# Two-pass attention and two MLPs on one core: the first chunk's weights copied out of PSUM by two engines, and the last piece of G made inside the first iteration

**Profiler page.** One profiled execution on the slowest core, in us unless ns is written; L12 is line 12 of the kernel. 1 busy time (PEld: TensorE's weight loads), 2 busy tenths in 40 slices (PEclk: granted clock), 3 DMA queues, 4 the chain that ended last, 5 costly groups with the idle time before them and its releaser, 6 DMA issues.

```text
span 948.7 us, 12405 instructions
## 1 busy us (share of the span) xinstructions
PE 940.1 (99%) x4500; PEld 766.9 (81%) x4500; DVE 742.6 (78%) x1357; ACT 677.6 (71%) x1312; POOL 24.8 (3%) x43
## 2 busy tenths in 40 slices
PE   8999999999999999999999999999999999999998
PEld 6668887888887888887888887888887888888887
DVE  3678777987878887777887777898778797777774
ACT  4697777777776877776867776877766876767676
POOL 5400000000000000000000000000000000000000
PEclk9999999999999999999999999999999999999999
DMA  9200000000001001000000010000000000100000
GB/s 361 88 1 12 19 6 23 13 11 23 14 10 24 1 22 23 1 23 20 4 22 18 6 23 16 8 22 14 10 23 11 12 21 2 23 21 3 16 11 16
DMA packets 48059, 23.65 MB, mean 25 GB/s; under 512 B 32640, under 2 KB 47488, under 8 KB 47488
## 3 DMA queue, kind: packets, MB, share of 16 engines
q1 hardware_dynamic: 47568, 22.38, 8.4%
q10 hardware_dynamic: 432, 0.51, 0.2%
HBM read 10.60 MB, written 6.39 MB: 18 GB/s over the span
## 4 chain that ended last, share of the span: by engine, by line
PE 95%; ACT 2%; DVE 1%; DMA 1%; issue 0%; SPq 0%; DVEq 0%
PE ps L514 10%; PE ps L534 9%; PE ps L517 9%; PE ps L515 9%; PE ps L538 9%; PE ps L535 9%; PE ps L475 9%; PE ps L473 9%; PE ps L472 9%; PE ps L492 9%; DMA x_t<-x_transposed 1%; PE ps L351 1%; ACT leaky L621 1%; ACT relu_hi L620 1%; PE ps L436 1%; PE ps L361 0%
## 5 line engine op out<-in xcount | busy, mean ns | idle before, releaser
L641 ACT ACTIVATE gelu<-ps 128x512 f32<-128x512 f32 (+1 forms) x400 | 236.0, 590 | 242.9 <-PE ps L538 241.3
L822 DVE TENSOR_TENSOR gelu_lo<-gelu,gelu_hi 128x512 fp32r<-128x512 f32 (+1 forms) x400 | 270.7, 677 | 153.6 <-ACT gelu_hi L642 153.5
L811 DVE TENSOR_TENSOR relu_lo<-leaky,relu_hi 128x512 fp32r<-128x512 f32 (+1 forms) x400 | 271.5, 679 | 18.9 <-ACT leaky L621 5.8
L642 ACT ACTIVATE gelu_hi<-ps 128x512 fp32r<-128x512 f32 (+1 forms) x400 | 234.2, 585 | 0.0
L623 ACT ACTIVATE leaky<-ps 128x512 f32<-128x512 f32 (+1 forms) x379 | 226.6, 598 | 0.0
L809 DVE CAST relu_hi<-leaky 128x512 fp32r<-128x512 f32 (+1 forms) x379 | 155.3, 410 | 9.4 <-ACT leaky L623 9.4
L475 PE MATMUL ps<-relu_lo,w_out_hi 128*128 128x512 f32 (+1 forms) x400 | 155.1, 388 | 1.5 <-DVE relu_lo L811 1.5
L514 PE MATMUL ps<-gelu_hi,w_out_lo 128*128 128x512 f32 (+1 forms) x400 | 154.9, 387 | 0.0
L534 PE MATMUL ps<-y_hi,w_in_lo 128*128 128x512 f32 (+1 forms) x400 | 154.4, 386 | 0.5 <-ACT gelu_hi L642 0.5
L517 PE MATMUL ps<-gelu_lo,w_out_hi 128*128 128x512 f32 (+1 forms) x400 | 154.0, 385 | 0.0
L492 PE MATMUL ps<-a_stack,g_stack 128*128 128x512 f32 (+1 forms) x400 | 153.9, 385 | 0.0
(11 more groups left out here) (112 smaller groups left out, 587.5 us busy)
## 6 DMA issues: line engine op xcount, KB each, us to landing
x_t<-x_transposed SPq DMA_DIRECT2D x5, 960.0 KB, 12.1
a_stack<-hi_t SPq DMA_DIRECT2D x176, 16.0 KB, 1.8
a_stack<-lo_t SPq DMA_DIRECT2D x176, 16.0 KB, 1.8
w_out_sb<-w_out SPq DMA_DIRECT2D x2, 1024.0 KB, 13.3
w_in_sb<-w_in SPq DMA_DIRECT2D x2, 1024.0 KB, 15.0
out_chunks<-out_sb SPq DMA_DIRECT2D x3, 240.0 KB, 2.7
out_chunks<-out_sb SPq DMA_DIRECT2D x3, 224.0 KB, 2.7
out_chunks<-out_sb SPq DMA_DIRECT2D x3, 208.0 KB, 2.7
```

What stands on the lines that cost most here:

```text
L811: nc.vector.tensor_tensor(relu_lo[:, p % DEPTH, 0:w], leaky[:, p % DEPTH, 0:w], relu_hi[:, p % DEPTH, 0:w].bitcast(fp32), ALU.subtract).th ...
L822: nc.vector.tensor_tensor(gelu_lo[:, f % DEPTH, 0:w], gelu[:, f % DEPTH, 0:w], gelu_hi[:, f % DEPTH, 0:w].bitcast(fp32), ALU.subtract).the ...
```

**Old kernel.**

| what | value |
|---|---|
| time, median of 3 | 951.27 us (951.02 to 951.89) |
| profiled execution | 950.82 us, its span 948.7 us |
| PE busy | 940.1 us (99%) |
| DVE busy | 742.6 us (78%) |
| ACT busy | 677.6 us (71%) |
| chain that ended last, shares | PE 95%, ACT 2%, DVE 1%, DMA 1% |
| granted TensorE clock | 0.999 |

**Task.**

```python
def mab(q, kv):
    s = scale * (q @ kv.T)
    s = s - s.max(-1, keepdims=True)
    a = np.exp(s)
    a /= a.sum(-1, keepdims=True) + 1e-09
    return a @ kv
h = mab(inducing, x)                # 32 x 128, over all tokens
x = mab(x, h)                       # 12480 x 128
h1 = x @ moe_w_in;  x = np.maximum(0.01 * h1, h1) @ moe_w_out            # hidden size 2048
h2 = x @ moe2_w_in; x = (h2 / (1 + np.exp(-1.702 * h2))) @ moe2_w_out    # hidden size 2048
```

**Modification.** The four transposes of chunk 0 go to two PSUM banks, two to each, and each pair signals. ScalarE copies the first half of the columns, VectorE the second, between the first and the second piece of `g_stack`. The last piece of G leaves its place before iteration 0: its product comes on TensorE behind the first-layer product of step 3, its rounding on ScalarE in step 4, its split on VectorE in step 5. The scores of chunk 1 move from step 1 to step 2 and to another bank, and first wait for three pieces of `g_stack`. The piece is first used in step 12.

```diff
--- before.py
+++ after.py
@@ -56,7 +56,9 @@
     NORM_AT = ((1, 2),) + tuple((4 * g, 2) for g in range(1, STACKS))
 
 
-    SECOND_S2, SECOND_AT, SECOND_EXP, SECOND_TURN, SECOND_COPY = 1, 2, 3, 9, 10
+    SECOND_S2, SECOND_AT, SECOND_EXP, SECOND_TURN, SECOND_COPY = 2, 2, 3, 9, 10
+
+    G_LAST, G_LAST_HI, G_LAST_SPLIT = 3, 4, 5
 
     WARM_UP = 14
     ALL_CONSTS = 3 + QUARTERS
@@ -152,7 +154,8 @@
         STAT_BANK, HT_BANK = 4, 0
         PEAKS, MASS = slice(0, QUARTERS), slice(256, 257)
 
-        FIRST_BANK, TURN_BANK, G_BANK = (1, 6), (4, 7), (2, 3, 5, 7)
+
+        FIRST_BANK, TURN_BANK, G_BANK = (1, 5), (4, 7), (2, 3, 5, 6)
 
         H2_BANK, Y_BANK, OUT_BANK = (2, 3), (4, 7), (5, 6)
 
@@ -177,7 +180,7 @@
         ht_folded, ht_ready = sem("ht_folded"), sem("ht_ready")
 
         first_ready, first_steps, first_exp = sem("first_ready"), sem("first_steps"), sem("first_exp")
-        first_turned, first_stacked = sem("first_turned"), sem("first_stacked")
+        first_turned, first_by_act, first_by_dve = sem("first_turned"), sem("first_by_act"), sem("first_by_dve")
         g_ready, g_hi_ready, g_split = sem("g_ready"), sem("g_hi_ready"), sem("g_split")
 
         s2_ready, scores_turned, peak2_ready = sem("s2_ready"), sem("scores_turned"), sem("peak2_ready")
@@ -245,6 +248,10 @@
         def stacks_before(c):
 
             return c // 2
+
+        def first_bank(c, half):
+
+            return TURN_BANK[half] if c == 0 else TURN_BANK[1]
 
         def h1_bank(n):
 
@@ -438,6 +445,8 @@
                 last.then_inc(s2_ready, 1)
 
             def first_scores(c):
+                if c == 1:
+                    pe.wait_ge(g_split, 3)
                 for q in range(QUARTERS):
                     last = nc.tensor.matmul(ps[0:SPAN, FIRST_BANK[c], q * M:(q + 1) * M],
                                             x_t_q[:, q, c * SPAN:(c + 1) * SPAN], h_t[:, 0:M], start=True, stop=True)
@@ -446,9 +455,10 @@
             def turn_first(c):
                 pe.wait_ge(first_steps, 8 * (c + 1))
                 for q in range(QUARTERS):
-                    last = nc.tensor.transpose(ps[:, TURN_BANK[c], q * SPAN:(q + 1) * SPAN],
+                    last = nc.tensor.transpose(ps[:, first_bank(c, q // 2), q * SPAN:(q + 1) * SPAN],
                                                pack[:, q, :, :].rearrange("p s m -> p (s m)"), ident[0:SPAN, 0:SPAN])
-                last.then_inc(first_turned, 1)
+                    if q % 2:
+                        last.then_inc(first_turned, 1)
 
             pe.wait_ge(ht_ready, 1)
             first_scores(0)
@@ -457,7 +467,6 @@
             g_piece(1)
             g_piece(2)
             turn_first(0)
-            g_piece(3)
 
             def iteration(i):
                 for p in range(TILES):
@@ -480,7 +489,9 @@
                     if exists(i):
                         n = i * TILES + p
                         if i <= 1 and p == 0:
-                            pe.wait_ge(first_stacked, i + 1)
+                            pe.wait_ge(first_by_act, i + 1)
+                        if i == 0 and p == 0:
+                            pe.wait_ge(first_by_dve, 1)
                         if i >= 2 and p == 0:
                             pe.wait_ge(stack_loaded[i % 2], 256 * stacks_before(i))
                         if i == 0 and p % 4 == 0:
@@ -493,8 +504,9 @@
                                          start=True, stop=True).then_inc(h1_ready, 1)
                     if i == 0 and p == SECOND_S2:
                         first_scores(1)
+                    if i == 0 and p == G_LAST:
+                        g_piece(PIECES - 1)
                     if i == 0 and p == SECOND_TURN:
-                        pe.wait_ge(g_split, PIECES)
                         turn_first(1)
                     for g in range(STACKS):
                         if S2_AT[g] == (i, p):
@@ -596,14 +608,14 @@
                 nc.scalar.activation(e0[:, :], e0[:, :], ACT.Exp, scale=SCALE).then_inc(first_exp, 1)
 
             def copy_first(c):
-                act.wait_ge(first_turned, c + 1)
-                nc.scalar.copy(a_stack[:, c, 0:width(c)], ps[:, TURN_BANK[c], 0:width(c)]).then_inc(first_stacked, 1)
+                act.wait_ge(first_turned, 2 * c + 1 + c)
+                begin, end = 0, (width(c) // 2 if c == 0 else width(c))
+                nc.scalar.copy(a_stack[:, c, begin:end], ps[:, first_bank(c, 0), begin:end]).then_inc(first_by_act, 1)
 
             exp_first(0)
-            for j in range(3):
+            for j in range(PIECES - 1):
                 g_hi_piece(j)
             copy_first(0)
-            g_hi_piece(3)
 
             def exp2(g):
                 act.wait_ge(shifted, g + 1)
@@ -623,6 +635,8 @@
                             nc.scalar.activation(leaky[:, p % DEPTH, 0:w], h1, ACT.Prelu, alpha=SLOPE).then_inc(relu_ready, 1)
                     if i == 0 and p == SECOND_EXP:
                         exp_first(1)
+                    if i == 0 and p == G_LAST_HI:
+                        g_hi_piece(PIECES - 1)
                     if i == 0 and p == SECOND_COPY:
                         copy_first(1)
                     if i == 1 and p == STEP_TABLE:
@@ -747,7 +761,7 @@
                 done = 8 * c
                 dve.wait_ge(first_steps, done + 6)
                 if c == 1:
-                    dve.wait_ge(first_turned, 1)
+                    dve.wait_ge(first_turned, 2)
                 nc.vector.tensor_copy(pack[:, :, 0:2, :].bitcast(fp32r), a0_twice).then_inc(first_steps, 1)
                 dve.wait_ge(first_steps, done + 7)
                 nc.vector.tensor_tensor(pack[:, :, 2:4, :], a0_twice, pack[:, :, 0:2, :], ALU.subtract).then_inc(first_steps, 1)
@@ -755,7 +769,11 @@
             shift_first(0)
             weigh_first(0)
             pack_first(0)
-            for j in range(PIECES):
+            g_piece(0)
+            dve.wait_ge(first_turned, 2)
+            half = width(0) // 2
+            nc.vector.tensor_copy(a_stack[:, 0, half:width(0)], ps[:, first_bank(0, 1), half:width(0)]).then_inc(first_by_dve, 1)
+            for j in range(1, PIECES - 1):
                 g_piece(j)
 
             def prepare_scores(g, k):
@@ -831,6 +849,8 @@
                         shift_first(1)
                     if i == 0 and p == SECOND_AT + 2:
                         weigh_first(1)
+                    if i == 0 and p == G_LAST_SPLIT:
+                        g_piece(PIECES - 1)
                     if i == 0 and p == SECOND_AT + 4:
                         pack_first(1)
                     for g in range(STACKS):
```

**Outcome.** About level: a run takes 0.13% more time than it did.

Over 22 executions of each kernel the median went from 951.33 us (950.80 to 952.62) to 952.37 us (951.10 to 954.39). The ratio is 1.0013, with a 95% interval of 1.0007 to 1.0018: slower by about 1 us, within the 0.2% of "no change" and within the range of 950.6 to 952.6. The profiled execution took 951.81 us, with a span of 949.7 us.

The account below looks back on a forecast made before the run. TensorE bounds from iteration 1 on, VectorE decides in steps 4 to 7 of iteration 0: 0.70 - 0.15 - 0.2 = 0.35 us later at step 10, so about 951.6 us against 951.27, within 950.6 to 952.6.

Parts of the forecast that it names:

- VectorE in steps 4 to 7 decides: Iteration 0: VectorE is behind there; the last split, 0.70 to 0.75 us ahead of the pack, makes step 10 0.35 us later.
- The lost time stays to the end: From step 10 of iteration 0 on: ScalarE paces the rest of the iteration, then TensorE is busy, so the delay stays.
- the moved rounding cancels on ScalarE: ScalarE, iteration 0: first ReLU 0.45 us earlier, but the moved rounding takes its 0.48 us back in step 4.
- the shared copy: Ahead of step 0: with chunk 0's copy shared, the first product can start about 0.25 us earlier.
- The strongest way to slower: TensorE waits in two or three steps, chunk 1's scores for the third split: some 2 us, 953.3 us; slower chance 0.03.

**Why the prediction was right, and what it missed.**

**What the change does to the median.** The kernel got slower by about 1 us of 951, in two parts. The first is in both traces of the changed kernel: 0.30 and 0.31 us lost by step 10 of iteration 0, because VectorE splits the last piece of G (0.74 us) ahead of the pack of chunk 1. The second is in some executions only, and it is the larger: their mean clock is lower. Executions with a mean clock of 0.999 or more have a median of 951.71 us, 0.38 us over before; 9 of the first 22 had a mean clock of 0.998 or less and took 952.87 to 954.39 us, and they lift the median to 952.37 us. The changed kernel was never traced in such an execution. Two variants of it were, and there TensorE's clock was at half, for 3.41 us and for over 6 us, early in iteration 0.

**That VectorE in steps 4 to 7 decides: right.** The forecast was 0.35 us at step 10, worked out as 0.70 us of split less 0.15 us by which VectorE comes earlier and 0.2 us that TensorE has to spare. Measured from VectorE's copy of `h_t`, which lies ahead of all that was changed, to the ReLU of step 10 it is 18.65 us against 18.34 us, 0.31 us. The terms came out one by one: VectorE reaches the stretch 0.17 us earlier (13.40 us behind that copy instead of 13.57), the split takes 0.66 us of it (from 50.89 to 51.55), the pack ends 0.48 us later, and TensorE, which had 0.28 us between pack and transposes, starts the transposes 0.26 us later. With the split alone moved behind the pack, steps 4 to 10 took 7.58 us, against 7.92 us with the change and 7.42 us before. With the last piece late but chunk 0 copied whole by ScalarE the distance was 18.66 us; with the copy shared but the last piece in its old place it was 18.35 us. The lost time stays to the end, as said: 0.26 us ahead of the copy of `h_t`, these 0.31 us and about 0.4 us at iteration 5 make up the 1.0 us by which the two traces differ.

**That the moved rounding cancels on ScalarE: right in kind, too large in size.** The forecast was that sharing the copy and moving the rounding away bring the first ReLU 0.45 us earlier, and that the rounding takes the same back in step 4. The first ReLU came 0.31 us earlier. The term mis-sized is the shared copy: the two halves take 0.37 and 0.42 us where the whole took 0.59 us, and VectorE's half begins only behind the last of the four transposes, so the first product starts 0.11 us earlier (5.55 us behind the copy of `h_t` instead of 5.66) and not 0.25 us. The two did not quite cancel either: the ReLU of step 4 is 0.19 us earlier than before, and that of step 5, behind the moved rounding, 0.29 us later (12.16 us against 11.87). By step 8 this was made up, as ScalarE had idled for TensorE there in the kernel before: the ReLU of step 8 comes 15.04 us behind the copy of `h_t`, against 15.08 us.

**What was left out: the clock.** The step that failed is the silent one that taking work off TensorE ahead of step 0 costs nothing while TensorE is not the bound there. The product of the last piece had filled the time between chunk 0's transposes and step 0. Without it TensorE waits 0.56 us for the copy and then 0.33 us for the third split, with small transposes and scores around them, and 10 of the 33 executions had a low mean clock. What that means inside an execution is seen in two traces. In one of the changed kernel with the last split moved behind the pack, the granted clock was 0.50, which is 1.2 instead of 2.4 GHz, for 3.41 us from 44.88 us on, after waits of 0.57 and 0.33 us, and step 4 came 1.62 us later than without the dip. In one with step 0 kept waiting for 2.03 us the clock fell within that wait, just before 44 us, and stayed at half until between 50 and 51 us. The nine low executions of the changed kernel have a median of 954.09 us, 2.4 us over the others, which is more than the 1.62 us; how long their dips were is not known. What each kernel waited, and how often the mean clock was 0.998 or less:

| kernel | wait ahead of step 0, us | wait of chunk 1's scores, us | executions with a low clock |
|---|---|---|---|
| before | none | none | 0 of 49 |
| changed | 0.56 | 0.33 | 9 of 22, then 1 of 11 |
| changed, split behind the pack | 0.57 | 0.33 | 2 of 11 |
| copy shared, last piece in its old place | none | 0.28 | 0 of 11 |
| last piece late, copy whole on ScalarE | 0.68 | none | 0 of 11 |
| changed, idle time filled with a product | none | 0.27 | 0 of 11 |
| changed, step 0 kept waiting | 2.03 | none | 5 of 6 |

The 49 executions of before are those beside the later runs; for the 22 of the first comparison no clock is on record, and the longest took 952.62 us. The last two rows were measured side by side and point one way: with one extra product, which computes nothing that is used, no execution has a low clock, and with a longer wait most have. The changed kernel was not run beside these two, so its own place between them rests on its earlier series. The other rows are thin: 0 of 11 is compatible with a rate as low as the 1 or 2 of 11 of their neighbours. And the filler product did not bring the median down: it was 952.17 us, partly because of time outside the traced span in five of its 11 executions. So that idle time brings the dips is well supported; that filling it wins back the time is not shown.

The Trainium skill, page "TensorE: Matmul & The Clock Gate", section "What's actually happening", says that a monitor in the hardware sets the clock by how busy TensorE has been of late, and that its trace events show only full and half rate. By that, the traces agree: the levels are 1.00 and 0.50, and the two falls came within a wait of 2.03 us and 1.3 us behind waits of 0.57 and 0.33 us. The same page of the Trainium skill, section "Terms", puts the penalty of a stretch at half rate at half its length. Worked out from it as an estimate, 3.41 us would cost 1.7 us; the trace has 1.62 us, which agrees.

**The strongest way to slower** was a wait of TensorE's own in each of two or three steps, 953.3 us. One part of it came: the scores of chunk 1 waited 0.33 us for the third split. The others did not; TensorE waited only 0.9 us in all for `relu_lo`, less than the 1.5 us of before. That the median, 0.77 us over the forecast 951.6 us, still lay within the range is in part luck: the range had no term for the clock, and the low clocks came in 9 of 22 executions, under half. Every one of those nine lies outside it.

**What to carry to other kernels.**

A work item that an engine does while it is not the bottleneck can still be holding something: here one product of 1 us filled a gap of TensorE, and with it taken out, the clock was low in 10 of 33 executions, and the one such dip that can be compared cost 1.62 us, more than the change lost by itself. When a piece is moved to a later place, place each of its three parts by its own engine's slack: the split was needed only in step 12 and cost 0.34 us by standing ahead of the pack in step 5, which placing it in step 9 gave back. And read a shift of the median together with the mean clock of every execution, since a profile of one execution may show only the undisturbed kind.

**What was not expected of the hardware.**

A half-rate stretch of 3.41 us came with TensorE waits of no more than 0.57 us at a time ahead of it in the iteration. Low mean clocks do not come at a fixed rate: 9 of 22 executions of the changed kernel in one series, 1 of 11 in another.

The DMAs that load chunk 5's attention weights end close to the moment at which TensorE needs them. They are issued one behind another by SyncE, mostly 0.59 us each, but one of them takes longer, and by how much varies. The issues of the first eight of these DMAs, as minimum, median and maximum in ns, in the trace of before and in that of the changed kernel with TensorE's idle time filled by a product:

```profile
L296 SPq DMA_DIRECT2D a_stack<-hi_t x8: 513/592/1202, 187.8 to 193.2; - x8
```

```profile
L303 SPq DMA_DIRECT2D a_stack<-hi_t x8: 507/592/2043, 188.7 to 194.9; - x8
```

With a longest issue of 1.20 us the product of iteration 5 did not wait, and with 0.98 us (last piece late, copy not shared) it did not either. With 1.61 us, in two traces, it came 0.1 to 0.2 us late, with 1.93 us (the changed kernel) 0.4 us, with 2.04 us 0.65 us. The loss is kept to the end: with the filler product the span is 1.5 us over before, which 0.49 us ahead of the copy of `h_t`, 0.32 us up to step 10 and these 0.65 us make up. Six of the seven traces of changed code have a wait there and the only trace of before has none, so whether the change has a part in it stays open. Against a systematic part in the time speaks that the kernel with the copy shared and the last piece in its old place had 0.3 us of this wait and a median of 951.45 us, where before had 951.42 us.
